# Turned tiles in PSUM banks of their own, joined down-projections, and the next block's operands made earlier

**Profiler page.** One profiled execution on the slowest core, in us unless ns is written; L12 is line 12 of the kernel. 1 busy time (PEld: TensorE's weight loads), 2 busy tenths in 40 slices (PEclk: granted clock), 3 DMA queues, 4 the chain that ended last, 5 costly groups with the idle time before them and its releaser, 6 DMA issues.

```text
span 1958.0 us, 29009 instructions
## 1 busy us (share of the span) xinstructions
PE 1905.0 (97%) x10603; PEld 1705.8 (87%) x10603; DVE 1080.9 (55%) x1775; ACT 805.0 (41%) x1469; POOL 1234.2 (63%) x1246
## 2 busy tenths in 40 slices
PE   8899999999999999999999999899999999999998
PEld 7788888888888888889888888798888888988797
DVE  3555775555556575555555555657555555555655
ACT  5543334333344443433333434444334343343442
POOL 3544567666665876666666666687666666666582
PEclk8999999999999999999999999999999999999999
DMA  9452222112222313222222222222222221222110
GB/s 208 112 136 66 65 76 76 65 65 65 65 68 74 97 57 95 65 65 65 77 75 65 65 65 65 87 65 98 75 65 65 65 65 65 65 74 77 55 44 33
DMA packets 159644, 146.59 MB, mean 75 GB/s; under 512 B 60944, under 2 KB 130064, under 8 KB 159248
## 3 DMA queue, kind: packets, MB, share of 16 engines
q1 hardware_dynamic: 159504, 144.74, 24.8%
HBM read 136.86 MB, written 7.86 MB: 74 GB/s over the span
## 4 chain that ended last, share of the span: by engine, by line
PE 92%; DVE 4%; POOL 1%; issue 1%; ACT 1%; DMA 1%; SPq 0%; DVEq 0%; ACTq 0%; POOLq 0%
PE banks L1110 15%; PE banks L1111 15%; PE banks L1129 15%; PE banks L1112 15%; PE banks L1131 15%; PE banks L1130 15%; DVE xc L853 1%; PE banks L1051 1%; DVE t_sum L848 1%; PE banks L1074 1%; PE banks L1031 0%; PE banks L1038 0%; PE banks L1066 0%; DMA rows_k<-in_k 0%; DVE h_sb L897 0%
## 5 line engine op out<-in xcount | busy, mean ns | idle before, releaser
L937 DVE SCALAR_TENSOR_TENSOR acc<-banks,prob,acc 128x512 f32<-128x512 f32 x516 | 387.4, 751 | 521.5 <-PE banks L1131 521.3
L1110 PE MATMUL banks<-xc,w1c 128*128 128x384 f32 x1722 | 588.9, 342 | 28.6 <-DVE xc L853 12.7
L1111 PE MATMUL banks<-xc,w1c 128*128 128x384 f32 x1722 | 582.1, 338 | 0.0
L1112 PE MATMUL banks<-xc,w1c 128*128 128x384 f32 x1722 | 580.4, 337 | 0.0
L646 POOL TENSOR_TENSOR w1c<-w_sum,w1c 128x512 fp32r<-128x512 f32 x246 | 320.9, 1326 | 333.7 <-ACT w1c L709 333.7
L1129 PE MATMUL banks<-w2c,h_sb 128*128 128x512 f32 x1260 | 499.7, 397 | 8.2 <-DVE h_sb L915 4.8
L1131 PE MATMUL banks<-w2c,h_sb 128*128 128x512 f32 x1260 | 500.6, 397 | 0.0
L1130 PE MATMUL banks<-w2c,h_sb 128*128 128x512 f32 x1260 | 498.6, 396 | 0.0
L755 ACT ACTIVATE h_sb<-banks 128x384 fp32r<-128x384 f32 x384 | 188.8, 492 | 699.1 <-DVE banks L871 244.5
L652 POOL TENSOR_TENSOR w2c<-raw,w2c 128x512 fp32r<-128x512 f32 x210 | 270.1, 1308 | 227.2 <-ACT w2c L715 227.2
L1110 PEld LDWEIGHTS banks<-xc,w1c 128*128 128x128 f32 x1722 | 324.9, 189 | 74.0 <-issue 20.6
(11 more groups left out here) (89 smaller groups left out, 1555.7 us busy)
## 6 DMA issues: line engine op xcount, KB each, us to landing
raw<-in_moe_w SPq DMA_DIRECT2D x219, 512.0 KB, 4.1
raw<-in_moe_w_out SPq DMA_DIRECT2D x9, 512.0 KB, 3.9
out<-acc SPq DMA_DIRECT2D x18, 256.0 KB, 2.0
rows_q<-in_q SPq DMA_DIRECT2D x16, 256.0 KB, 5.2
rows_k<-in_k SPq DMA_DIRECT2D x16, 256.0 KB, 5.7
rows_v<-in_v SPq DMA_DIRECT2D x16, 256.0 KB, 4.4
x_dram<-x_ring SPq DMA_DIRECT2D x12, 256.0 KB, 3.5
xr<-x_dram SPq DMA_DIRECT2D x2, 1536.0 KB, 6.4
```

The lines of the kernel that those rows point to most:

```text
L937: ins = nc.vector.scalar_tensor_tensor(row, y, prob[:, m, e:e + 1], row, ALU.mult, ALU.add)
L1110: nc.tensor.matmul(dst, w_hi, xc[:, at, kt, HI, :], start=opens and kt == 0, stop=False, skip_group_check=True)
L1111: nc.tensor.matmul(dst, w_hi, xc[:, at, kt, LO, :], start=False, stop=False, skip_group_check=True)
L1112: last = nc.tensor.matmul(dst, w_lo, xc[:, at, kt, HI, :], start=False, stop=kt == 1, skip_group_check=True)
```

**Timings so far.**

| | before |
|---|---|
| median of 3 runs | 1958.04 us (1957.92 to 1959.72) |
| profiled execution: its own time, its span | 1960.11 us, 1958.0 us |
| TensorE busy (matmul) | 1905.0 us, 97% |
| VectorE busy | 1080.9 us, 55% |
| GpSimd busy | 1234.2 us, 63% |
| ScalarE busy | 805.0 us, 41% |
| chain that ended last, share of TensorE | 92% |
| mean granted clock of TensorE | 0.989 of full speed |

**Computes.**

```python
out = np.zeros((N, D), dtype=np.float32)          # N 2304, D 512
for e in range(E):                                # 8 experts, F = 1024
    h = np.maximum(x @ w1[e], 0.0)
    ye = h @ w2[e]
    out += P[:, e:e + 1] * ye
x = out
h = np.maximum(np.maximum(x @ m_w1, x @ m_w2), x @ m_w3)   # 512 x 768 each
return (h @ m_wout).astype(np.float32)
```

**Change tried.** The six turned tiles of a block stay in six PSUM banks, and their high parts, low parts and sums are made from PSUM; ScalarE copies only the 256 values per partition of block "12" of three tiles (`copy_b12`). The first products of the second layer wait until the turned tile that lies in their bank has been read. For tiles 4, 2 and 5 the last two expert downs add into one bank, and VectorE adds them to `acc` once. The order of the turn is rewritten, with a combined step `T` that makes the four sums' high parts, and their low parts on GpSimd, in one instruction each for the parts 0 and 1. `x_ring` moves to memory that other tiles use later, and gives room to a second place `xc1` for operand "11" of the next block. The next block's sums, high and low parts are spread over the last six up steps of the second layer and the first step of the next block. In the last up step of each block's second layer the down tiles move to behind the low part "22" and behind product 4; in its first two steps the product `("m", u + 1, 2)` moves forward by one step. The core of the diff:

```diff
+            second = (u - 1) % UPS == UPS_E
             d = [("d", n, TILES[p]) for p in parts] if n is not None else []
             d = [[x] for x in d] + [[]] * 2
             prep, prep_s = ([], []) if first else prepare(u)
             prep2 = [("w2", down_after(u))] if up_of(u)[2] == 1 else []
             low = {c: [("mlo", u, c)] if up_of(u)[2] == 2 else [] for c in CORNERS}
-            steps = [*prep, ("m", u, 5)] + ([] if first else [("m", u, 2)]) + \
-                [("c", u, "11"), *d[0], ("m", u, 6), ("lo", u, "11"), *prep_s,
+            d = [[], [], *d] if last else d + [[], []]
+            steps = [*prep, ("m", u, 5)] + ([] if first or second else [("m", u, 2)]) + \
+                [("c", u, "11"), *d[0], ("m", u, 6), ("lo", u, "11"), *([] if last else prep_s),
                  ("m", u, 3), ("c", u, "12"), *d[1], *prep2, ("m", u, 7), ("lo", u, "12"), ("c", u, "22")]
-            steps += [] if last or first else [("m", u + 1, 1)]
-            steps += [*load_ahead(u), ("lo", u, "22"), *low["12"], ("m", u, 4), ("c", u, "21"), ("lo", u, "21"), *low["22"], *low["11"], *low["21"]]
+            if last:
+                steps += [("lo", u, "22"), *d[2], *load_ahead(u), *low["12"], ("m", u, 4), *low["22"], *d[3], ("c", u, "21"),
+                          ("lo", u, "21"), *prep_s]
+            else:
+                steps += [*d[2]] + [("m", u + 1, 2 if first else 1)] + [*load_ahead(u), ("lo", u, "22"), *low["12"], ("m", u, 4), *d[3],
+                          ("c", u, "21"), ("lo", u, "21"), *low["22"]]
+            steps += [*low["11"], *low["21"]]
...
+        SUMS = ("T4", "T1", "T2", "T3")
 
         def makes_lo(i, name):
-            return "pool" if i < 2 and name == "A" and i == 0 or i % 2 + (i == 0) and name in ("22", "T3") else "dve"
+            return "pool" if name == "T" or i == 0 and name in ("A", "22", "T3") else "dve"
...
-                    for i, name in ((1, "21"), (5, "T2"), (2, "22"), (6, "T3"), (3, "T4")):
-                        at = step.index(("m", u, i))
-                        step[at + 1:at + 1] = [("xl", 2 * b, name, None)]
+                    for x, lo, hi in ((("m", u, 1), "21", "T2"), (("m", u, 5), "T2", "22"), (("c", u, "11"), "22", "T3"),
+                                      (("m", u, 6), "T3", "T4"), (("lo", u, "12"), "T4", None)):
+                        at = step.index(x)
+                        step[at + 1:at + 1] = [("xl", 2 * b, lo, None)] + ([("xh", 2 * b, hi, None)] if hi else [])
...
-            order += [("d", n - 1, 4), *prep, ("d", n, 0), *prep_s, ("d", n, 3), ("turn", b, 0), ("d", n - 1, 2), ("turn", b, 3),
-                      ("d", n, 1), *operands(i, "hA0 lA0"), ("d", n - 1, 5), *operands(i, "tT10 tT20 hT10 hT20 h220"), ("turn", b, 1),
-                      ("d", n, 2), *operands(i, "tT30 tT40 lT10 hT30 hT40 hA1"),
-                      ("d", n, 4), *operands(i, "lT20 lA1 l220 lT30"), ("turn", b, 2),
-                      ("d", n, 5), *operands(i, "hA2 lT40 lA2"), ("turn", b, 4),
-                      ("m", u, 1), *operands(i, "tT11 tT21 hT11 hT21 h221"), ("turn", b, 5),
-                      ("m", u, 2), *operands(i, "tT31 tT41 lT11"), ("m", u + 1, 1),
-                      *operands(i, "tT12 hT12 tT22 hT22 lT12 h222 l221 l222 hT31 tT32 hT32 lT21 lT22 lT31 lT32 tT42 hT41 hT42 lT41 lT42")]
+            order += [("d", n - 1, 4), *prep, ("d", n, 0), *prep_s, ("d", n, 3), ("d", n, 4), ("turn", b, 0), ("turn", b, 3),
+                      *operands(i, "hA0 h220 tT10 tT20 lA0"), ("d", n, 1), ("turn", b, 4), *operands(i, "tT30 tT40 hT0 l220"),
+                      ("d", n - 1, 2), ("turn", b, 1), *operands(i, "hA1 h221 lT0"), ("d", n, 2),
+                      *operands(i, "tT11 tT21 lA1 tT31 tT41"), ("d", n - 1, 5), ("turn", b, 2), *operands(i, "hA2 hT1 lA2 l221"), ("d", n, 5),
+                      ("m", u, 1), *operands(i, "lT1"), ("turn", b, 5), ("m", u, 2), *operands(i, "h222 tT12 hT12 tT22 lT12 hT22 l222 lT22"),
+                      ("m", u + 1, 1), *operands(i, "tT32 hT32 tT42 lT32 hT42 lT42")]
...
-                    if b < NB - 1 and (g, j) == (QUARTS2 - 1, 1):
-                        at = [i for i, x in enumerate(step) if x[0] == "c"]
-                        for name, c in zip(("T4", "T3", "T2", "T1"), reversed(at)):
-                            step[c + 1:c + 1] = [("xt", 2 * b + 2, name, None)]
-                    if b < NB - 1 and not more:
-                        late = {2: "11", 6: "T1", 3: "21", 7: "T2", 4: "22"}
-                        mixed = []
-                        for x in step:
-                            mixed.append(x)
-                            if x[0] == "m" and x[2] in late:
-                                mixed.append(("xh", 2 * b + 2, late[x[2]], None))
-                        step = mixed + [("xh", 2 * b + 2, "T3", None), ("xh", 2 * b + 2, "T4", None)]
-                        at = step.index(("mlo", u, "12"))
-                        step[at:at] = [("xl", 2 * b + 2, "11", None)]
-                        at = step.index(("mlo", u, "11"))
-                        step[at:at] = [("xl", 2 * b + 2, "T1", None)]
+                    if b < NB - 1 and g:
+                        i = 2 * b + 2
+                        extra = {(1, 0): {"11": [("xt", i, "T1", None)]}, (1, 1): {"11": [("xt", i, "T2", None)]},
+                                 (1, 2): {"11": [("xt", i, "T3", None)]}, (2, 0): {"11": [("xt", i, "T4", None), ("xh", i, "11", None)]},
+                                 (2, 1): {"11": [("xl", i, "11", None)]},
+                                 (2, 2): {"11": [("xh", i, "T1", None)], "12": [("xl", i, "T1", None)]}}[g, j]
+                        for c in extra:
+                            at = step.index(("c", u, c))
+                            step[at + 1:at + 1] = extra[c]
+                        if not more:
+                            step += [("xh", i, "21", None)]
...
+        JOINED = (4, 2, 5)
+
+        def opens_sum(n, t):
+            return n % DOWNS == UPS_E - 2 and t in JOINED
+
+        def ends_sum(n, t):
+            return n % DOWNS == UPS_E - 1 and t in JOINED
...
+                    own = opens_sum(*tile) and tile[1] == JOINED[0]
+                    d_home[tile] = 6 if own else 3 if tile[0] < EARLY_STEPS else 3 + turns_of[0] % 2
...
+        def turned_tile(b, t):
+
+            u = b * UPS + UPS_E
+            bank = {0: x_number(u), 3: 1, 1: x_number(u + 1), 4: 2, 2: 6, 5: 7}[t]
+            return banks[:, bank, :].rearrange("p (k n) -> p k n", n=P)
...
+        def x_block(i, r, c, part):
+            if i % 2 and (r, c) != (1, 2):
+                return turned_tile(i // 2, (c - 1) * TPC + part)[:, 2 * r - 2:2 * r, :]
...
+            if name == "11" and i and i % 2 == 0:
+                return xc1
...
-            def turned_rows(b, t):
-                nth = turn_number[b, t]
-                act.wait_ge(acc_turned, nth)
-                if t == 0:
+            def copy_b12(b, t):
+                act.wait_ge(acc_turned, turn_number[b, t])
+                if t == TPC:
                     operands_made(act, 2 * b)
-                nc.scalar.activation(xr[:, :, t * P:(t + 1) * P], banks[:, 6 + nth % 2, :].rearrange("p (k n) -> p k n", n=P),
-                                     ACT.Copy).then_inc(xr_copied, 1)
+                nc.scalar.activation(x_block(2 * b + 1, 1, 2, t - TPC), turned_tile(b, t)[:, 0:2, :], ACT.Copy).then_inc(b12_copied, 1)
...
+                if i % 2:
+
+                    dve.wait_ge(x_hi, hi_number["xh", i, "A" if name in ("T1", "T4") else "22", part])
...
+                if opens_sum(n, t):
+                    return
...
+                tile = {(UPS_E, 1): 0, (UPS_E, 2): 3, (UPS_E + 1, 1): 1, (UPS_E, 5): 4}.get((s, i))
+                if tile is not None:
+                    x_set = 2 * (u // UPS) + 1
+                    pe.wait_ge(t_ready, max(t_number["xt", x_set, n, tile % TPC] for n in SUMS))
+                    pe.wait_ge(x_lo_dve, lo_number["dve"]["xl", x_set, "A" if tile < TPC else "22", tile % TPC])
...
+                first, last_part = not ends_sum(n, t), not opens_sum(n, t)
                 for ft in range(2):
                     cols = slice(ft * D, (ft + 1) * D)
                     a_hi, a_lo = h_sb[:, slot, HI, ft, tok], h_sb[:, slot, LO, ft, tok]
-                    nc.tensor.matmul(dst, a_hi, w2c[:, slot, HI, cols], start=ft == 0, stop=False)
-                    nc.tensor.matmul(dst, a_hi, w2c[:, slot, LO, cols], start=False, stop=False)
-                    last = nc.tensor.matmul(dst, a_lo, w2c[:, slot, HI, cols], start=False, stop=ft == 1)
+                    nc.tensor.matmul(dst, a_hi, w2c[:, slot, HI, cols], start=first and ft == 0, stop=False, skip_group_check=True)
...
-                nth = turn_number[b, t]
-                pe.wait_ge(acc_done, place_of_tile[b * DOWNS + UPS_E - 1, t])
-                if nth > 2:
-                    pe.wait_ge(xr_copied, nth - 2)
-                else:
```

(136 more changed lines are left out.)

10 lines of the change are left out of this document (4 added, 6 removed).

**Forecast.** The prediction took TensorE, busy 1905.0 of 1958.0 us, to bound the kernel. Winning 8 us at the turns and 5 to 6 us at the block ends, together 13 us, gave 1945 us, stated as 1945.5 us, between 1939 and 1954.5.

**Outcome.** The edit saved 1.3% of the run time.

The changed kernel takes 1932.68 us (median of 4 runs, 1931.34 to 1934.15) against 1958.14 us for the kernel before (4 runs). The ratio is 0.9868, with a 95% interval of 0.9851 to 0.9886: 25.5 us less.

A forecast was written before the change was run, and what follows sets the result against it.

The forecast's parts named there:

- Only idle time can be won: Whole kernel: TensorE's matmuls stay as they are, so only its 53.0 us of idle time can be won.
- The turns: 2.5 to 3 us each, 8 us in all: At the three turns between layers, TensorE's waits of about 16 us shrink by 2.5 to 3 us a turn.
- the guess that half would remain: At each turn, the last tile's chain of some 2 us stays behind its turn, against two products of 1.05 us.
- the copy that left the chain: At the turn, ScalarE's copy to SBUF, 0.58 us a tile, leaves the chain from turn to operand.
- the additions that left VectorE: At the turn, VectorE is relieved of three accumulator additions of 0.75 us each.
- fewer and larger jobs: At the turn, the change gives VectorE fewer, larger jobs; no size of its own.
- GpSimd's help: At the turn, GpSimd makes the low parts of two thirds of the sums; no size of its own.
- The block ends: 5 to 6 us: At three block ends, spread operand work and two moved down tiles win about 2 us of each 3.5 us wait.
- The way to slower: At each turn, two GpSimd low-part jobs add 5.2 us; only block ends win, about 1968 us; chance of slower 0.08.

**Why the prediction was wrong.**

**Only idle time can be won.** This step failed. The prediction looked at TensorE's 53.0 us without work and took its busy time as fixed. Busy fell from 1905.0 to 1893.9 us with the same matmuls, 9.4 us of it behind 605 us. In the trace of before, the clock fell to 1.2 GHz at one of three turns and at all three block ends, behind waits of 0.7 to 2 us; in the changed kernel's trace it stays at 2.4 GHz behind 605 us. Filling those waits of the old kernel with matmuls whose result nobody reads, which shortens no wait of the real work, made it 3.7 us faster (ratio 0.9977, 0.9967 to 0.9986), with a mean granted clock of 0.992 to 0.995 in its runs against 0.989 to 0.992. The stretches of its trace show 5.4 us: 1.5 us at the second turn, 3.0 us at the last end, and 0.9 us at the first two ends, where VectorE takes the rest back. The prediction had no term for this. The clock does not fall each time: with the old block ends put back into the changed kernel, the same waits stood at all three ends, and it fell behind two. The Trainium skill, in "TensorE: Matmul & The Clock Gate" (Part 1), says of the clock gate that "the default state is throttled, and activity releases the throttle". The trace of before agrees: the clock stands at 0.50 behind waits, and is back at 1.00 after TensorE has worked on (at 1949.6 us in the last end).

**The turns: 2.5 to 3 us each, 8 us in all.** The mechanism, shorter waits for low parts at the turn, was right; the size was half of what came. Measured by the time at which equal sums of matmul columns were done, the three turns gave 5.0, 6.5 and 5.0 us, or about 15 us without the clock's 1.5 us. This is the main cause of the 25.5 us. The first turn's waits went from 5.5 to 1.0 us in all. The step that failed is the guess that half would remain because of the last tile's chain of copy, sum, high and low part. In the changed kernel that chain runs from the last transpose at 628.5 us to product 5 at 631.3 us and is covered by the products ahead of it but for a gap of 0.2 us.

The list of causes was incomplete too. The prediction gave the gain to the copy that left the chain, the additions that left VectorE, fewer and larger jobs, and GpSimd's help. Undone one at a time in the changed kernel, these cost 0.6 us a turn (whole copies back, 1932.35 us in all), 0.2 to 0.3 us (no joined downs, 1932.37 us) and no more than 0.3 us (the sums' low parts on VectorE, 1931.51 us); the larger jobs on ScalarE were not undone. So none of those three alone makes the gain; what they make together was not measured. What the prediction passed over was the order: put alone into the old kernel, with the tiles still copied through two banks, it gave 2.4 us a turn without the clock, and 13.3 us of measured time (ratio 0.9930, 0.9915 to 0.9945), 3.9 us of which the trace puts at block ends where the clock did not fall. How the order does it is seen on ScalarE, which does its jobs in the order of the list. The kernel before, timeline of ScalarE:

```profile
623.64 0.88 ACT L729 ACTIVATE xc<-t_sum 128x256 fp32r<-128x256 f32 x2 [2.78 <-DVE t_sum L848]
624.43 0.40 ACT L729 ACTIVATE xc<-xr 128x256 fp32r<-128x256 f32 x1
624.73 0.58 ACT L781 ACTIVATE xr<-banks 128x512 f32<-128x512 f32 x1
...
627.75 0.63 ACT L729 ACTIVATE xc<-xr 128x512 fp32r<-128x512 f32 x1
```

It stands still for 2.78 us, waiting for a sum, while a transpose that began at 622.33 us waits behind it to be copied until 624.73 us. The tile turned at 625.51 us (tile 2), which product 1 needs, gets its high part at 627.75 us, 2.2 us later. With the new order alone ScalarE stands still for 1.18 us there, and the high part comes 1.3 us behind the turn (626.48 us) of the same tile:

```profile
623.53 0.75 ACT L730 ACTIVATE xc<-t_sum 128x256 fp32r<-128x256 f32 x2 [1.18 <-DVE t_sum L849]
...
627.76 0.63 ACT L730 ACTIVATE xc<-xr 128x512 fp32r<-128x512 f32 x1
```

Most of the order's gain comes behind product 1. The timeline of TensorE at products 1 and 5, in the kernel before (first two rows) and with the new order alone:

```profile
629.93 0.42 PE L1110 MATMUL banks<-xc,w1c 128*128 128x384 f32 x1 [1.97 <-DVE xc L853]
635.21 0.41 PE L1110 MATMUL banks<-xc,w1c 128*128 128x384 f32 x1 [1.44 <-DVE xc L853]
629.98 0.42 PE L1113 MATMUL banks<-xc,w1c 128*128 128x384 f32 x1 [1.51 <-DVE xc L854]
634.29 0.41 PE L1113 MATMUL banks<-xc,w1c 128*128 128x384 f32 x1 [0.47 <-DVE xc L854]
```

Three more waits behind these, 1.25 us together, are gone as well, and a new one of 0.8 us for `acc` stands ahead of a transpose. In the changed kernel tile 2 is turned at 624.89 us and its high part starts 0.6 us later:

```profile
625.53 0.60 ACT L778 ACTIVATE xc<-banks 128x512 fp32r<-128x512 f32 x1 [1.42 <-PE banks L1208]
```

Product 1 then starts at 627.34 us, behind a wait of 0.46 us, where it started at 629.93 us behind 1.97 us; 1.3 us of that lead were there ahead of the turn. The 2.6 us of a turn that the order alone does not give were not taken apart fully: taken back alone, the copy and the joining cost 0.8 to 0.9 us of them. The waits say where the 2.6 us lie. From the new order alone to the changed kernel, the 0.8 us for `acc` are gone, product 1 waits 1.05 us less and product 5 0.5 us less. A wait of 0.7 us for `m_sb` in the first up step is gone too, where a product of the next up step stands in its place, and one of 0.3 us for `r_sb` has come. What made each of these go was not tried by itself.

**The block ends: 5 to 6 us.** This was right for the waits, which fell by 1.4, 1.6 and 2.7 us, 5.7 us in all. The wait for the hidden low parts is gone, as foreseen. The time won there is more: 2.7, 2.6 and 5.6 us, or 10.9 us, and the difference of 5.2 us goes to the clock, which no longer falls behind the ends. With the old ends put back the kernel took 1938.0 us, 5.3 us more than the changed kernel's 1932.7 us, or 7.0 us more by what each won on the kernel before in its own comparison; there the clock fell behind two ends and not behind the third, which kept its 3.0 us. So, of some 27 us between the two traces behind 600 us, about 15 are the turns, 6 the waits at the ends, and 7 the clock (5.2 us at the ends, 1.5 us at the second turn).

**The way to slower: GpSimd's joined low parts of 2.6 us each hold products 4 to 7.** They take 2.4 us each, close to the estimate, but no wait of that length came of them: with these parts on VectorE the time did not change (1931.51 us).

**What to carry to other kernels.**

Where engines do their jobs in a fixed order, look for the job that the bottleneck needs next and for what stands ahead of it in each list; here moving jobs gave 2.4 us a turn, and undoing any one of three reliefs cost 0.6 us at most. When several reliefs act at one place, each may be undone almost free of cost because the others cover for it; trying the old kernel with one of them tells more. And short waits of TensorE should be priced twice: once as waits, and once for the clock that may fall behind them.

**What the runs showed of the hardware.**

The clock fell though TensorE was never still for more than 2 us at a time behind 605 us, and not in every place with the same waits: behind all three block ends in the trace of the kernel before, two with the old ends put back into the changed kernel, none with the new order alone in the old kernel. What decides it, these runs do not show.

Some of VectorE's subtractions grew beside GpSimd's work in these traces, and some did not. In the kernel before two low parts with both inputs in SBUF took 1.83 us (timeline of VectorE), where one takes 0.41 us undisturbed; GpSimd was at work from 636.29 to 638.05 us and again from then on:

```profile
637.41 1.83 DVE L853 TENSOR_TENSOR xc<-t_sum,xc 128x256 fp32r<-128x256 f32 x2
```

In the changed kernel a low part with one input in PSUM kept its 0.68 us beside GpSimd's job from 623.42 to 625.82 us:

```profile
625.18 0.68 DVE L903 TENSOR_TENSOR xc<-banks,xc 128x512 fp32r<-128x512 f32 x1
```

The Trainium skill, in "SBUF — State Buffer" (SBUF: two separate sides), says that a VectorE operation with two inputs in SBUF and a GpSimd operation that reads SBUF exclude each other at a shared pair of ports. Both rows agree with it. What this was worth to the turn was not measured alone.
